# Reading the accumulators earlier and moving y by halves in a kernel of linear attention and two feed-forward layers

### Which function is being tuned?

```python
for t in range(S):                                   # q, k, v, alpha: [4, 8, 768, 48]
    state = alpha[:, :, t, :, None] * state + np.einsum('bhd,bhe->bhde', k[:, :, t], v[:, :, t])
    y[:, :, t] = np.einsum('bhd,bhde->bhe', q[:, :, t], state)
x = y.transpose(0, 2, 1, 3).reshape(3072, 384)
h = x @ w1_in                                        # [384, 2048]
sp = np.where(h > 20.0, h, np.log1p(np.exp(np.minimum(h, 20.0))))
x = (h * np.tanh(sp)) @ w1_out                       # [2048, 384]
h = np.maximum(x @ w2_in, 0.0)
return (h * h) @ w2_out
```

### Which lines change?

`read_acc` is called ahead of the gate of step 3, and the first `down` of a tile waits for each accumulator by itself. On DVE `att_mask` comes ahead of the chunk's other work and `att_x` after it; chunks begin one step earlier, with `att_x` at step 8 of the chunk in place of 7. Weights are loaded and split in eight parts of 384 KB per matrix, through seven staging slots, in place of four parts of 768 KB through three. y has two slots, and its move is issued half by SP and half by ACT, behind ACT's copy. Weight splits stand one step later, and the order of the first loads differs.

```diff
-HSLOT, GSLOT, STAGES = 3, 4, 3
-WCH = 4
+HSLOT, GSLOT, STAGES = 3, 4, 7
+WCH = 8
-X_AT = 7
+X_AT = 8
 def begins(s):
-    return 4 * s - 5
+    return 4 * s - 6
-        y = sb("y", [P, W])
+        y = sb("y", [P, 2, W])
+        def move_half(eng, s, half):
+            rows = slice(half * HP, half * HP + HD)
+            eng.dma_start(x_new[half * HD:(half + 1) * HD, s % 2, :, :],
+                          y[rows, s % 2, 0:KD * P]).then_inc(y_moved[s % 2], Q)
+            to = 2 * HD + half * HD // 3
+            eng.dma_start(x_new[to:to + HD // 3, s % 2, :, :],
+                          y[rows, s % 2, KD * P:W]).then_inc(y_moved[s % 2], Q)
             def move_y(s):
-                sp.wait_ge(y_ready, s + 1)
+                sp.wait_ge(y_ready, 2 * s + 1)
                 wait(sp, xlo_ready, s - 1)
-                for half in range(2):
...
+                move_half(sp, s, 0)
             for s in range(2):
                 load_chunk(s)
                 load_values(s)
-            load_weights(0, 0)
-            load_weights(0, 1)
-            load_chunk(2)
-            load_values(2)
-            load_weights(0, 2)
-            move_y(0)
-            load_chunk(3)
-            move_y(1)
+            for c in range(4):
+                load_weights(0, c)
+            move_y(0)
+            load_weights(0, 4)
+            load_weights(0, 5)
+            move_y(1)
+            load_chunk(2)
+            load_values(2)
...
             def down(it):
                 pe.wait_ge(glo_ready, it + 1)
-                if m == 0:
-                    wait(pe, res_ready, n * KD)
                 for c in range(KD):
+                    if m == 0 and n > 0:
+                        pe.wait_ge(res_ready, (n - 1) * KD + c + 1)
             def att_y(s):
-                room = room_of(s)
+                room, slot = room_of(s), s % 2
                 act.wait_ge(y_done, s + 1)
-                wait(act, y_moved, s * MOVES * Q)
-                act.activation(room.pairs(y[0:HD, :]), room.a[0:HD, :, :], ACT.Copy)
-                act.activation(room.pairs(y[HP:HP + HD, :]), room.b[HP:HP + HD, :, :], ACT.Copy).then_inc(y_ready, 1)
+                wait(act, y_moved[slot], s // 2 * MOVES * Q)
+                for row, bank in ((0, room.a), (HP, room.b)):
+                    act.activation(room.pairs(y[row:row + HD, slot, :]), bank[row:row + HD, :, :],
+                                   ACT.Copy).then_inc(y_ready, 1)
+
+                wait(act, xlo_ready, s - 1)
+                act.wait_ge(y_ready, 2 * s + 2)
+                move_half(act, s, 1)
             for it in range(LAST):                   # ACT
                 n, m = divmod(it, MT)
+                if m == LAG and n > 0:
+                    read_acc(n - 1)
                 if n < N1:
                     gate(it)
                 else:
                     read_h(it)
                 if it > IT2:
                     split_g(it - 1)
-                if m == LAG and n > 0:
-                    read_acc(n - 1)
...
             for it in range(LAST):                   # DVE
                 if it > 0:
                     split_g(it - 1)
-                if (s := chunk_at(it, X_AT)) is not None:
-                    att_x(s)
+                if (s := chunk_at(it, 3)) is not None:
+                    att_mask(s)
                 if (s := chunk_at(it, 5)) is not None:
                     att_state(s)
...
```

More of the change, by code:

```diff
@@ L136, in build @@
         mid_loaded = [sem(f"mid_loaded{i}") for i in range(2)]
-        mid_stored, out_stored, y_moved = sem("mid_stored"), sem("out_stored"), sem("y_moved")
+        mid_stored, out_stored = sem("mid_stored"), sem("out_stored")
+        y_moved = [sem(f"y_moved{i}") for i in range(2)]
         const_set, blank_set, ones_set = sem("const_set"), sem("blank_set"), sem("ones_set")
@@ L246, in _ @@
                 load_values(s)
-            load_weights(0, 0)
-            load_weights(0, 1)
+            for c in range(4):
[4 more added lines that the diff above has]
+            move_y(1)
             load_chunk(2)
             load_values(2)
-            load_weights(0, 2)
-            move_y(0)
-            load_chunk(3)
-            move_y(1)
-            load_values(3)
-            load_weights(0, 3)
             load_weights(1, 0)
             load_weights(1, 1)
+            load_weights(0, 6)
+            load_chunk(3)
+            load_values(3)
+            load_weights(1, 2)
+            load_weights(0, 7)
+            load_weights(1, 3)
             load_chunk(4)
@@ L261, in _ @@
             load_values(4)
-            load_weights(1, 2)
+            load_weights(1, 4)
+            load_weights(1, 5)
             load_chunk(5)
@@ L265, in _ @@
             load_values(5)
-            load_weights(1, 3)
+            load_weights(1, 6)
+            load_weights(1, 7)
             for s in range(6, CHUNKS + 2):
@@ L304, in att_scores @@
                 pe.wait_ge(qq_ready, s + 1)
-                wait(pe, y_ready, before(s))
+                wait(pe, y_ready, 2 * before(s))
                 for p in range(PAIRS):
@@ L416, in att_y @@
             def att_y(s):
-                room = room_of(s)
+                room, slot = room_of(s), s % 2
                 act.wait_ge(y_done, s + 1)
-                wait(act, y_moved, s * MOVES * Q)
-                act.activation(room.pairs(y[0:HD, :]), room.a[0:HD, :, :], ACT.Copy)
-                act.activation(room.pairs(y[HP:HP + HD, :]), room.b[HP:HP + HD, :, :], ACT.Copy).then_inc(y_ready, 1)
+                wait(act, y_moved[slot], s // 2 * MOVES * Q)
[5 more added lines that the diff above has]
+                move_half(act, s, 1)
             def att_x(s):
-                act.wait_ge(y_moved, (s + 1) * MOVES * Q)
+                act.wait_ge(y_moved[s % 2], (s // 2 + 1) * MOVES * Q)
                 wait(act, up_done, tiles_to_ring(s) * MT)
@@ L462, in _ @@
             att_y(0)
-            for m in range(MPC):
+            for m in range(4):
                 split_weights(0, m)
             att_kk_tok(1)
-            for m in range(MPC, 2 * MPC):
+            for m in range(4, 8):
                 split_weights(0, m)
@@ L469, in _ @@
             att_x(0)
-            for m in range(2 * MPC, 3 * MPC):
+            for m in range(8, 12):
                 split_weights(0, m)
@@ L488, in _ @@
                     att_y(s)
[L489 to L498, removed]
+                if 2 <= it < 6:
+                    split_weights(0, 10 + it)
+                if 0 < it <= MT:
+                    split_weights(1, it - 1)
+                if IT2 - MT < it <= IT2:
+                    split_weights(2, (it - 1) % MT)
+                if IT2 < it <= IT2 + MT:
+                    split_weights(3, (it - 1) % MT)
+                if (s := chunk_at(it, X_AT)) is not None:
+                    att_x(s)
             split_g(LAST - 1)
@@ L625, in _ @@
                     att_keep(s)
[L626 to L637, removed]
+                if it < 8:
+                    split_weights(0, 8 + it)
+                if 0 < it <= MT:
+                    split_weights(1, it - 1)
+                if IT2 - MT < it <= IT2:
+                    split_weights(2, (it - 1) % MT)
+                if IT2 < it <= IT2 + MT:
+                    split_weights(3, (it - 1) % MT)
                 if (s := chunk_at(it, 0)) is not None:
                     att_decay(s)
+                if (s := chunk_at(it, X_AT)) is not None:
+                    att_x(s)
                 if N1 - 1 <= n < N1 + N2 - 1 and m in (6, 8, 10):
```

### What did one profiled run look like?

The page is one execution under the profiler, slowest core; times in us unless marked ns, Lnnn a source line. Parts: engine busy times, 40 slices in busy tenths (PEclk is TensorE's granted clock), DMA queues, the critical chain, the costliest instruction groups (busy, mean ns, idle before and its releaser), DMA issues.

```text
span 950.5 us, 13193 instructions
## 1 busy us (share of the span) xinstructions
PE 903.0 (95%) x5340; PEld 755.9 (80%) x5340; DVE 382.6 (40%) x669; ACT 310.8 (33%) x616; POOL 2.1 (0%) x11
## 2 busy tenths in 40 slices
PE   5888999999999999999989999899899899899898
PEld 5788988888888888888878788788788788788786
DVE  6655563344443344432223345333233243243222
ACT  4434333334233333332333433322322222222222
POOL 0000000000000000000000000000000000000000
PEclk9889999999999999999999999999999999999999
DMA  8422423110320311121132130010100100000000
GB/s 273 143 94 91 151 68 101 51 50 30 113 85 24 117 50 51 46 63 39 70 133 67 34 100 0 27 41 1 66 1 1 67 1 1 33 1 1 34 0 34
DMA packets 30988, 55.96 MB, mean 59 GB/s; under 512 B 3664, under 2 KB 16208, under 8 KB 30928
## 3 DMA queue, kind: packets, MB, share of 16 engines
q1 hardware_dynamic: 30928, 55.13, 17.8%
HBM read 40.96 MB, written 9.44 MB: 53 GB/s over the span
## 4 chain that ended last, share of the span: by engine, by line
PE 88%; ACT 3%; DMA 3%; issue 2%; DVE 2%; SPq 1%; ACTq 0%; DVEq 0%
PE acc_ps L372 40%; PE up_ps L354 13%; PE up_ps L356 13%; PE up_ps L355 13%; DMA stage<-w_out 2%; PE bank_a L308 2%; PE bank_a L331 2%; ACT res L457 2%; PE bank_a L325 2%; PE bank_t L313 1%; PE bank_t L339 1%; DVE score L549 1%; DMA x_new<-y 0%; SPq L212 0%; ACT g_hi L436 0%
## 5 line engine op out<-in xcount | busy, mean ns | idle before, releaser
L372 PE MATMUL acc_ps<-g_hi,wout_hi 128*128 128x512 f32 (+1 forms) x624 | 236.0, 378 | 20.1 <-ACT res L457 20.1
L354 PE MATMUL up_ps<-x_hi,win_hi 128*128 128x512 f32 (+1 forms) x624 | 236.2, 379 | 9.3 <-DVE x_lo L560 7.9
L355 PE MATMUL up_ps<-x_lo,win_hi 128*128 128x512 f32 (+1 forms) x624 | 233.6, 374 | 0.0
L356 PE MATMUL up_ps<-x_hi,win_lo 128*128 128x512 f32 (+1 forms) x624 | 233.5, 374 | 0.0
L372 PE MATMUL acc_ps<-g_hi,wout_lo 128*128 128x512 f32 (+1 forms) x624 | 233.0, 373 | 0.0
L372 PE MATMUL acc_ps<-g_lo,wout_hi 128*128 128x512 f32 (+1 forms) x624 | 233.0, 373 | 0.0
L572 DVE TENSOR_TENSOR g_lo<-h,g_hi 128x512 fp32r<-128x512 f32 (+1 forms) x208 | 133.7, 643 | 104.8 <-ACT g_hi L436 104.7
L566 DVE TENSOR_TENSOR h<-h 128x512 f32<-128x512 f32 x96 | 66.4, 692 | 260.5 <-ACT h L441 260.5
L434 ACT ACTIVATE h<-up_ps 128x512 f32<-128x512 f32 (+1 forms) x112 | 60.1, 537 | 285.6 <-PE up_ps L356 285.6
L372 PEld LDWEIGHTS acc_ps<-g_hi,wout_hi 128*128 128x128 f32 x624 | 117.8, 189 | 44.1 <-DVE g_lo L572 15.8
L441 ACT ACTIVATE h<-up_ps 128x512 f32<-128x512 f32 x96 | 57.4, 598 | 287.0 <-PE up_ps L356 287.0
(11 more groups left out here) (72 smaller groups left out, 576.7 us busy)
## 6 DMA issues: line engine op xcount, KB each, us to landing
att_in<-alpha SPq DMA_DIRECT2D x24, 258.5 KB, 3.0
att_in<-k SPq DMA_DIRECT2D x24, 256.0 KB, 4.0
att_in<-q SPq DMA_DIRECT2D x24, 256.0 KB, 4.2
stage<-w_in SPq DMA_DIRECT2D x8, 768.0 KB, 6.5
stage<-w_out SPq DMA_DIRECT2D x8, 768.0 KB, 4.9
att_in<-v SPq DMA_DIRECT2D x24, 192.0 KB, 2.6
att_in<-mid_dram SPq DMA_DIRECT2D x6, 768.0 KB, 6.0
mid_dram<-res SPq DMA_DIRECT2D x5, 768.0 KB, 5.2
```

The lines of the kernel that those rows point to most:

```text
L354: pe.matmul(bank, win_hi[:, c, w], x_hi[:, c, cols], start=(c == 0), stop=False)
L355: pe.matmul(bank, win_hi[:, c, w], x_lo[:, c, cols], start=False, stop=False)
L356: last = pe.matmul(bank, win_lo[:, c, w], x_hi[:, c, cols], start=False, stop=(c == KD - 1))
L372: last = pe.matmul(acc_ps[c][:, wide], a, b, start=(m == 0 and i == 0), stop=(m == MT - 1 and i == 2))
```

### How long did it take before?

| | |
|---|---|
| the profiled execution's own time | 952.22 us |
| its span | 950.5 us |
| PE busy | 903.0 us (95%) |
| DVE busy, ACT busy | 382.6 us (40%), 310.8 us (33%) |
| chain that ended last, share of PE | 88% |
| 10 to 20 us: PE busy, granted clock, DMA | 5.82 us, 1.00, 349 GB/s |
| 20 to 25 us: PE busy, granted clock | 0.00 us, 0.54 |
| 25 to 30 us: PE busy, granted clock | 4.33 us, 0.50 |
| 30 to 130 us: PE busy | 90.23 us of 100 |
| 130 to 500 us: PE busy | 365.33 us of 370 |
| 500 to 950 us: PE busy | 429.51 us of 450 |

### What was predicted before the run?

PE was taken to bound the kernel, busy for 903.0 of 950.5 us, so only its idle 47.5 us could be won. Accumulators, start and masks gave 957.5 - 20 - 3.5 - 3.5 = 930.5 us, range 925 to 939 us.

### Faster or slower?

The kernel now needs 3.5% less time.

The kernel after takes 923.17 us (median of four executions, 920.79 to 924.50); the one before took 956.84 us in the same comparison. The ratio is 0.9653, with a 95% interval of 0.9615 to 0.969: about 33 us, or 3.5%, less.

A forecast was written before the change was run, and what follows sets the result against it.

The forecast's parts named there:

- PE's whole wait for the accumulators: At tile starts, PE waits for ACT to copy the accumulators: ten waits, 20.1 us, forecast to save all 20 us.
- the argument of the forecast: At tile boundaries, three accumulator copies of 0.60 us each, 1.8 us, fit into the 2.04 us up while ACT is idle.
- a further margin: At a tile's first down, the separate wait per accumulator bank gives extra room; no size given.
- The start: Before the first up: a second y slot removes a 2.79 us wait, moves land sooner; about 3.5 us earlier.
- The masks: In the chunks, DVE does masks before scan and state, so perhaps 3.5 of 7.0 us of PE waits go.
- The clock ... might gain a microsecond; I leave it out: From 20 to 30 us, clock at 0.50 to 0.54 after PE's idle stretch; possible microsecond gain, not counted.
- The three terms of idle time: PE's idle time: accumulators at tile starts 20 us, start 3.5 us, masks 3.5 us, all subtracted.
- The feared way to slower: First layer: finer loads and ACT's waits delay gates, 1.2 us in 22 chunks, losing 26 us: 963.5 us; slower 0.03.

### Why the prediction fell short of the gain

**The main cause: ACT reads the accumulators while PE does the `up`, not after the gate.** The forecast took off 20 us, PE's whole wait for the accumulators at the tile boundaries. The profiled wait fell from 20.1 to 1.1 us, and with this part alone the kernel took 931.2 in place of 956.2 us. With the whole change and only the gate put back ahead of the reading, it took 946.3 us, 23 above the 923.2 us of the kernel after, and 20.9 us of waits were back. The three copies need ACT for 1.6 us, PE's `up` takes 2.04 us, and ACT was idle then: the argument of the forecast held. It also said that the separate waits, one for each accumulator, give a further margin; they take 1 us off each wait where the gate goes first, and what they give where it doesn't was not measured.

**The start was forecast at 3.5 us, and measured 1.5 us.** The forecast took off the 2.79 us that ACT's copy of chunk 1's y had waited for the only slot of y, and 0.7 us for moves that land sooner. The copy came only 1.5 us earlier: chunk 1's matmuls end at 17.35 us, and ACT was splitting weights until 18.07 us. The moves took about as long as before: the last one landed at about 22.7 us, 4.7 us after the copy began, against about 5 us. Then DVE's four splits of weights, to 23.7 us, took back another 0.4 us, and the first `up` began at 24.21 in place of 25.67 us.

**The masks were forecast at 3.5 us; masks and what came with them gave 4.5 us.** Their waits fell by 7.8 us (9.7 to 1.9), but waits for qq rose by 3.0 and a new wait for x of 1.7 us came, while 1.4 us for the gate went. The reason given, that DVE does the masks first, isn't enough. With the chunks' order alone changed the mask waits were 9.3 us and the kernel 12 to 13 us slower, since the order took a chunk's matmuls from between `up` and `down` at tile boundaries of the first layer, and the accumulators' waits grew from 20.1 to 31.3 us. In the whole change the early reading hides this. With only the finer loads and the two slots of y, the mask waits were 6.9 us; only with the order as well did they fall, to 1.9 us in the kernel after and to 1.8 us with the gate put back ahead of the reading.

**The failed step: "The clock ... might gain a microsecond; I leave it out", and a wait priced at its listed length.** The three terms of idle time came out at 19.0 + 1.5 + 4.5 = 25.0 us, where the forecast had 27. The measured gain is 33 us. Two things are missing from the sum.

The first is the clock, put at nothing. In the kernel before, the granted clock was 0.50 (1.2 of 2.4 GHz) not only from 24 to 30 us, in the first ups, but also from 62 to 68 us; afterwards it was 0.55 from 24 to 30 us and low for 3 to 4 us near 80 us. The forecast looked at the first of these alone, and it subtracted from the median of 957.5 us what it read in an execution of 952.2 us. Over 30 executions of the kernel before, the mean clock ran from 0.983 to 0.992 and the time from 959.9 to 951.3 us. A straight line through them gives 0.77 us for each 0.001 of clock and leaves a fifth of the variance unexplained. The median clock rose from 0.9875 to 0.993, which is worth about 4 us by this line (an estimate). The Trainium skill ("TensorE: Matmul & The Clock Gate", Terms) takes as the penalty the time at a reduced clock, multiplied by one less the clock's share. By that rule the 0.0055 of clock would be some 5 us (an estimate); the 30 executions give four fifths of it, as some low clock falls where PE idles and costs nothing.

The second is that a wait costs more than its listed length. At the second layer's boundaries a step took 7.12 us with a listed wait of 2.76 us and 4.08 us without, so 3.04 us went; with the gate put back, 6.11 to 6.13 us with a listed 1.78. That is 0.25 to 0.28 us more each time, and 1.7 us for the six; for nine waits fewer it makes about 2.5 us, if the first layer's cost as much (an estimate). The profile counts this as busy time. It fits the two profiled executions: their spans differ by 29.3 us, of which 25.1 are idle time and 4.2 busy time for the same matmuls, while the low clock took 5.5 us from PE's busy stretches before and 4.2 us after, only 1.4 us less (by windows of 2 us). So 25 us of idle time, 2.5 us beyond the listed waits and some 4 us of clock make about 32 of the 33 us. The rest is within the scatter: the kernel before had medians from 954.6 to 957.5 us.

That a kept clock is worth such amounts was tried in one run: with 24 small matmuls filling PE's idle stretch before the first up, the kernel after took 919.89 us at a mean clock of 0.997 to 1.000, 2 to 3 us less. Where the kernel before loses its clock differs between executions. In the profiled one all of it that PE was busy in lies between 24 and 70 us. One theory was that each 2.8 us wait for the accumulators drops it. Filling these waits in the second layer, with nothing else changed, left the time at 954.7 against 954.6 us (ratio 0.997 to 1.001), so the six waits there account for 2.9 us at most. That stalls in the first 130 us do the rest was only argued: it wasn't tried in the kernel before.

**The feared way to slower didn't come.** The finer loads and ACT's own moves were to hold up gates by 1.2 us a chunk. With these parts alone the kernel was 7 to 9 us faster, and after the change PE shows no wait above the profile's listing past 100 us.

### What carries over to other kernels?

Where one engine drains accumulators and also feeds the pipeline, put the draining at the point where the last accumulation ends, ahead of work that becomes ready later, and check its length against the matmuls that the consumer still has in between. Parts of such a change don't add up: the order of the chunks cost 12 to 13 us by itself and nothing visible once the reading was early, so an unrelated piece of PE's work may be what hides a wait. When a start is forecast from one wait that goes, ask what else holds the same instruction (here its matmuls and the splits ahead of it), and follow the in-order queues of all engines up to the first consumer. Price a wait by the length of the step with it and without it, not by its listed length, and take the granted clock of busy stretches as a term of its own, from several executions.

### What did the hardware show that was not expected?

- The executions of one kernel differ by up to 8.5 us (951.3 to 959.9 us in 30), and most of that goes with their mean granted clock (0.992 to 0.983), at 0.77 us for each 0.001.
- A wait of PE of 2.76 us in a stream of 128x512 matmuls lengthened the step by 3.04 us, one of 1.78 us by 2.03 us, at full clock.
- A stall early in the kernel may have an effect beyond itself: with PE filled before the first up, the clock stayed up from 20 us on, also near 80 us where it had been low, and the spread of the executions was 1.1 us in six, against 3.7 us in four. That the later stretch follows from the fill isn't shown.
- The clock can fall after 2.76 us of idle PE (to 0.50 for about 3.5 us, in one profiled execution), but filling six such waits changed nothing measurable, so it is not the rule there.
